# Splitting three folded weight pieces on GpSimd instead of VectorE in an attention and two-layer feed-forward kernel

## The edit

For pieces 2, 3 and 4 ScalarE copies the bank unrounded to SBUF, to one half of the tile AB, which block 0 does not use otherwise. GpSimd then writes the rounded half with a copy, and the low half with a subtraction. TensorE waits for ScalarE's raw copy before it makes the next piece, and for GpSimd's low half before `up1` reads the piece. Pieces 1, 5, 6 and 7 are split as before. FOLD_AT names the slots in which the pieces are made; they are those of before.

```diff
     assert sum(PIECES) == J and J // 2 in PIECE_AT and all(CT * n * P == 512 for n in PIECES)
+    BY_POOL = 2, 3, 4
+    FOLD_AT = None, 0, 2, 4, 6, 8, 10, 12
     QUARTER, UNIT = J * C // 4, J * C // 8
...
         fold_made, fold_hi, fold_lo = map(sem, ("fold_made", "fold_hi", "fold_lo"))
+        fold_raw, pool_fold_hi, pool_fold_lo = map(sem, ("fold_raw", "pool_fold_hi", "pool_fold_lo"))
         first_made, first_hi, first_lo = map(sem, ("first_made", "first_hi", "first_lo"))
...
             return slice(PIECE_AT[n] * P, (PIECE_AT[n] + PIECES[n]) * P)
+        def by_pool(n):
+            return sum(1 for x in BY_POOL if x <= n)
+        def raw_piece(n):
+            return AB[:, n % 2, :].rearrange("p (c w) -> p c w", c=CT)
...
+            def fold_split(n):
+                k = by_pool(n)
+                pool.wait_ge(fold_raw, k)
+                nc.gpsimd.tensor_copy(wf_hi[:, :, columns(n)], raw_piece(n)).then_inc(pool_fold_hi, 1)
+                pool.wait_ge(pool_fold_hi, k)
+                low_half(wf_lo[:, :, columns(n)], raw_piece(n), wf_hi[:, :, columns(n)]).then_inc(pool_fold_lo, 1)
             pool.wait_ge(square_rows_summed, 1)
...
                         product_0(1, 0)
+                    if first and j - 1 in FOLD_AT and FOLD_AT.index(j - 1) in BY_POOL:
+                        fold_split(FOLD_AT.index(j - 1))
                     if exists(t) and not q_by_vector(t, j):
...
                     pe.wait_ge(w1_in[1], 16)
-                if n >= 2:
-                    pe.wait_ge(fold_lo, n - 1)
+                if n - 1 in BY_POOL:
+                    pe.wait_ge(fold_raw, by_pool(n - 1))
+                elif n >= 2:
+                    pe.wait_ge(fold_lo, n - 1 - by_pool(n - 1))
                 else:
...
                     elif isinstance(t, int) and t == 0 and j in PIECE_AT:
-                        pe.wait_ge(fold_lo, PIECE_AT.index(j))
+                        n = PIECE_AT.index(j)
+                        if n in BY_POOL:
+                            pe.wait_ge(pool_fold_lo, by_pool(n))
+                        else:
+                            pe.wait_ge(fold_lo, n - by_pool(n))
                     done = split_product(h1(t, j), wf_hi[:, c, cols], wf_lo[:, c, cols],
...
                     if j == 0:
-                        pe.wait_ge(fold_lo, len(PIECES) - 1)
+                        pe.wait_ge(fold_lo, len(PIECES) - 1 - len(BY_POOL))
                     if j % 2 == 0:
...
                             fold_first(1, 1)
-                        if isinstance(t, int) and t == 0 and j in PIECE_AT[:-1]:
-                            fold(PIECE_AT.index(j) + 1)
+                        if isinstance(t, int) and t == 0 and j in FOLD_AT:
+                            fold(FOLD_AT.index(j))
                     if not second_of_2 and (x := stage(t, j - LAG_DOWN1)):
...
                 act.wait_ge(fold_made, n)
-                nc.scalar.activation(wf_hi[:, :, columns(n)], folded, ACT.Copy).then_inc(fold_hi, 1)
+                if n in BY_POOL:
+                    if by_pool(n) > 2:
+                        act.wait_ge(pool_fold_lo, by_pool(n) - 2)
+                    nc.scalar.activation(raw_piece(n), folded, ACT.Copy).then_inc(fold_raw, 1)
+                else:
+                    nc.scalar.activation(wf_hi[:, :, columns(n)], folded, ACT.Copy).then_inc(fold_hi, 1)
...
                         yT_split(t - 1)
-                    if isinstance(t, int) and t == 0 and j - 1 in PIECE_AT[:-1]:
-                        fold_split(PIECE_AT.index(j - 1) + 1)
+                    if isinstance(t, int) and t == 0 and j - 1 in FOLD_AT:
+                        fold_split(FOLD_AT.index(j - 1))
                     if u2:
...
             def fold_split(n):
-                dve.wait_ge(fold_hi, n)
+                dve.wait_ge(fold_hi, n - by_pool(n))
                 nc.vector.tensor_tensor(wf_lo[:, :, columns(n)], folded, wf_hi[:, :, columns(n)].bitcast(fp32),
...
                         rest(0, at - LAG_REST_0)
-                    if first and j - 1 in PIECE_AT[:-1]:
-                        fold_split(PIECE_AT.index(j - 1) + 1)
+                    if first and j - 1 in FOLD_AT and FOLD_AT.index(j - 1) not in BY_POOL:
+                        fold_split(FOLD_AT.index(j - 1))
                     if j in V_AT and exists(t) and exists(t + 1) and not first:
```

## The computation

```python
qn = q / (norm(q, axis=1) + 1e-6);  kn = k / (norm(k, axis=1) + 1e-6)
s = kn.T @ qn / tau                       # 256 x 256
a = exp(s - s.max(-1));  a /= a.sum(-1) + 1e-9
x = v @ a                                 # 6016 x 256

h = x @ w_in                              # 256 -> 2048
P = a0 + a1*h + a2*h**2 + a3*h**3
Q = 1 + |b0|*|h| + |b1|*h**2
x = (P / (Q + 1e-6)) @ w_out              # 2048 -> 256

h = x @ w_in2
out = (h * clip(h + 3, 0, 6) / 6) @ w_out2
```

## The kernel as it stood

| | before |
|---|---|
| time, median of 3 runs | 1106.9 us (1106.87 to 1107.74) |
| profiled execution: its time, one of the three runs | 1106.87 to 1107.74 us |
| profiled execution: its span | 1105.1 us |
| TensorE (PE) busy | 1094.8 us, 99% |
| VectorE (DVE) busy | 895.3 us, 81% |
| ScalarE (ACT) busy | 866.2 us, 78% |
| GpSimd (POOL) busy | 779.6 us, 71% |
| chain that ended last, by engine | PE 92%, DVE 5%, ACT 1% |
| granted TensorE clock | 9 tenths or more in every slice |

### Profiler output for the unedited kernel

One profiled execution on the slowest core, in us unless ns is written; L12 is line 12 of the kernel. 1 busy time (PEld: TensorE's weight loads), 2 busy tenths in 40 slices (PEclk: granted clock), 3 DMA queues, 4 the chain that ended last, 5 costly groups with the idle time before them and its releaser, 6 DMA issues.

```text
span 1105.1 us, 15700 instructions
## 1 busy us (share of the span) xinstructions
PE 1094.8 (99%) x4966; PEld 914.9 (83%) x4966; DVE 895.3 (81%) x1288; ACT 866.2 (78%) x1461; POOL 779.6 (71%) x624
## 2 busy tenths in 40 slices
PE   9999999999999999999999999999999999999998
PEld 8877688888888888888888888888888888888888
DVE  6799988888888888788788788788888888877742
ACT  6799888877877877777787787788777787777744
POOL 0469799777777777677677777777767767776653
PEclk9999999999999999999999999999999999999999
DMA  9950010010011011011011011001001001001010
GB/s 347 295 167 1 1 20 1 0 29 11 1 20 20 1 20 20 1 19 19 0 19 19 1 20 20 1 7 33 1 1 23 12 1 20 0 2 20 1 20 15
DMA packets 105472, 33.92 MB, mean 31 GB/s; under 512 B 92982, under 2 KB 98742, under 8 KB 105398
## 3 DMA queue, kind: packets, MB, share of 16 engines
q1 hardware_dynamic: 104960, 32.65, 11.9%
q10 hardware_dynamic: 438, 0.39, 0.1%
HBM read 26.87 MB, written 6.16 MB: 30 GB/s over the span
## 4 chain that ended last, share of the span: by engine, by line
PE 92%; DVE 5%; issue 1%; ACT 1%; DMA 0%; POOL 0%; SPq 0%; DVEq 0%; ACTq 0%
PE H L486 15%; PE H L488 15%; PE H L487 15%; PE OP L487 7%; PE OP L488 7%; PE OP L486 7%; PE YP L486 7%; PE YP L488 7%; PE YP L487 7%; PE OP L517 3%; DVE H L1030 1%; DVE T L1023 1%; DVE g_hi L1038 1%; DVE SQ L1045 1%; PE OP L686 1%
## 5 line engine op out<-in xcount | busy, mean ns | idle before, releaser
L431 POOL TENSOR_TENSOR SQ<-SQ,AB 128x512 f32<-128x512 f32 (+1 forms) x174 | 224.0, 1288 | 239.4 <-ACT SQ L820 239.4
L445 POOL TENSOR_TENSOR g_lo<-R,g_hi 128x512 fp32r<-128x512 f32 (+1 forms) x191 | 243.5, 1275 | 23.7 <-ACT g_hi L852 22.6
L437 POOL TENSOR_TENSOR g_lo<-SQ,Y 128x512 fp32r<-128x512 f32 (+1 forms) x192 | 247.7, 1290 | 12.7 <-DVE SQ L1073 12.6
L818 ACT ACTIVATE AB<-H,absb 128x512 f32<-128x512 f32 (+1 forms) x174 | 118.2, 680 | 138.2 <-PE H L488 138.1
L1023 DVE TENSOR_TENSOR T<-T,H 128x512 f32<-128x512 f32 (+1 forms) x192 | 128.9, 672 | 75.9 <-ACT T L826 75.5
L1038 DVE SCALAR_TENSOR_TENSOR g_hi<-H,coef,Y 128x512 fp32r<-128x512 f32 (+1 forms) x192 | 141.5, 737 | 60.0 <-ACT Y L839 59.4
L486 PE MATMUL H<-vT_hi,wf_hi 128*128 128x512 f32 (+1 forms) x384 | 149.3, 389 | 3.4 <-DVE wf_lo L989 1.8
L1079 DVE SCALAR_TENSOR_TENSOR R<-R,H 128x512 f32<-128x512 f32 (+1 forms) x192 | 128.1, 667 | 29.6 <-ACT R L845 28.1
L845 ACT ACTIVATE R<-H 128x512 f32<-128x512 f32 (+1 forms) x192 | 113.5, 591 | 48.0 <-PE H L488 48.0
L486 PE MATMUL YP<-g_hi,wd_hi 128*128 128x512 f32 (+1 forms) x384 | 149.3, 389 | 1.7 <-POOL g_lo L437 1.7
L1030 DVE SCALAR_TENSOR_TENSOR H<-T,coef,H 128x512 f32<-128x512 f32 (+1 forms) x192 | 143.0, 745 | 6.8
(11 more groups left out here) (124 smaller groups left out, 2075.3 us busy)
## 6 DMA issues: line engine op xcount, KB each, us to landing
qk<-in_q SPq DMA_DIRECT2D x22, 256.0 KB, 5.6
qk<-in_k SPq DMA_DIRECT2D x22, 256.0 KB, 6.2
out<-o_tok SPq DMA_DIRECT2D x88, 64.0 KB, 1.9
v_blocks<-in_v SPq DMA_DIRECT2D x80, 64.0 KB, 2.4
wd_raw<-in_moe_w_out SPq DMA_DIRECT2D x8, 512.0 KB, 9.6
wu_raw<-in_moe_w_in SPq DMA_DIRECT2D x4, 512.0 KB, 9.4
w_raw_a<-in_moe_w_in SPq DMA_DIRECT2D x2, 1024.0 KB, 7.9
v_blocks<-in_v SPq DMA_DIRECT2D x1, 512.0 KB, 7.0
```

The source lines that it names most:

```text
L431: nc.gpsimd.tensor_tensor(SQ[:, j % 4, 0:w], SQ[:, j % 4, 0:w], AB[:, j % 2, 0:w], ALU.add)\
L437: nc.gpsimd.tensor_tensor(g1_lo[:, j % 4, 0:w], SQ[:, j % 4, 0:w], Y[:, j % 2, 0:w], ALU.mult)\
L445: nc.gpsimd.tensor_tensor(g2_lo[:, j % 4, 0:w], R[:, j % 2, 0:w], g2_hi[:, j % 4, 0:w].bitcast(fp32), ALU.subtract).then_inc(g2_lo_done, 1)
```

## Measured

The kernel now needs 1.2% more time.

| | before | after |
|---|---|---|
| time, median of 4 runs each | 1107.32 us (1106.87 to 1107.74) | 1119.87 us (1119.25 to 1120.12) |
| ratio, 95% interval | | 1.0116 (1.0104 to 1.0128) |
| profiled execution: its own time | one of 1106.87 to 1107.74 us | 1120.07 us |
| profiled execution: its span | 1105.1 us | 1118.3 us |
| TensorE busy | 1094.8 us, 99% | 1099.1 us, 98% |

The account below looks back on a forecast made before the run. In block 0 it took VectorE as the fullest engine, with TensorE waiting for pieces' low halves. Delays of 4.2 + 6.4 = 10.6 us on 1106.9 gave 1117.5 us, range 1113.5 to 1121.

Parts of the forecast that it names:

- Piece 2's delay: Block 0, piece 2's first chunk: low half ready near 70.9 us instead of 66.7, so TensorE starts 4.2 us later.
- The loop of 10.5 us: Block 0, pieces 3 and 4: some 10.5 us between piece starts instead of 7.3, adding 3.2 us twice.
- Nothing wins it back: After block 0's delays: TensorE needs nearly its whole time for the later work, so the 10.6 us stay.
- The clock: TensorE when idle: it may also lose granted clock; given no size and left to the range.
- VectorE's relief: Block 0: pieces ready in time, 1.06 us wait gone, shorter VectorE slots worth about 0.5 us a pair; 1105 us, chance 0.05.

## Review

### Why the prediction was right, and which terms were off

The forecast was 1117.5 us, 10.6 us slower, in a range of 1113.5 to 1121; measured were 1119.87 us, 12.5 us slower. The mechanism was the one forecast. The centre was too low by about 2 us, because it held nothing for the clock; a first delay that was forecast 0.7 us too long hid part of that.

**The main cause.** Pieces 2, 3 and 4 reach TensorE late because GpSimd's split stands behind `quotient_lo` and `product_0`, two operations that hang on VectorE's results for earlier chunks. VectorE in turn gets to those only after TensorE's chunk that was held up: the four engines wait for one another in a ring, and one turn of it took 11.8 and 11.0 us where the starts of two pieces had been 7.3 us apart. With the same GpSimd work moved ahead of the two operations the kernel took 1109.62 us, 3.1 us over the kernel before instead of 12.5; with only the wait added and no work at all, it already took 6.7 us more.

**Piece 2's delay: right in kind, a little large.** The sum had the piece ready at 70.9 us and TensorE 4.2 us late. It was ready at 68.85 + 1.27 = 70.12, and TensorE started at 70.27, 3.5 us late. GpSimd's copy, estimated at 0.9 us, took 0.61, and `product_0` ahead of it ended at 68.22 us and not at 68.69, since GpSimd's work already ran 0.4 us earlier in this execution. The subtraction took the 1.27 us that had been set down. The Trainium skill, "GPSIMD Engine Reference", section 4.1 "Engine selection", has GpSimd about twice as slow as VectorE with two inputs and "roughly line-rate" with one; the trace agrees for two inputs (1.27 us against 0.68). For one input it has GpSimd's 0.61 us, and no copy of this size on VectorE to compare with.

**The loop of 10.5 us: right, with two small errors that cancel.** The sum put 10.5 us between the starts of two pieces, where there had been 7.3: 5.0 from TensorE's start to the end of VectorE's `horner_1`, then `rest`, `quotient_lo`, `product_0` and 2.2 for the split. With TensorE's clock kept full by otherwise useless matmuls, the distances of the piece starts were 10.44 and 10.43 us. The first part took 5.2 us (70.02 to 75.24), and the split 2.0 (78.43 to 80.40). The two turns cost 2 x (10.4 - 7.3) = 6.2 us, where 6.4 were in the sum. First delay and turns give 3.5 + 6.2 = 9.7 us; the kernel with the clock kept was 10.3 us over the kernel before.

**Nothing wins it back: right.** Behind piece 5 the starts lay 7.3 and 7.5 us apart, as before, and the piece starts' whole delay of 13.1 us (piece 5 started at 102.02 us instead of 88.94) is the difference of the spans, 13.2.

**The clock: left to the range, and the term that was missing.** The sum held nothing for it. TensorE stood idle for 4.95, 2.95 and 1.90 us, and behind each of the three waits part of its work ran at half the clock: a fold in 3.52 us of records instead of 1.89, stretches with 0.77, 0.76 and 0.87 granted. Keeping the clock brought the kernel from 1119.87 to 1116.80 us, by 3.1 us directly and by 2.3 us if each is set against its own runs of the kernel before. That is the part that the centre of the forecast missed, while the first delay came out 0.7 us shorter than forecast. With it, 9.7 us of delay and turns become 12.0 to 12.8, around the 12.5 measured. It counts because the slow matmuls lay in the ring itself: the slow chunk behind piece 2 took 2.69 us (70.27 to 72.96) where it takes 1.50 at the full clock (70.02 to 71.52, clock kept), and ScalarE waited for its end.

**VectorE's relief: no gain seen.** The forecast's way to a faster kernel rested on GpSimd being in time and VectorE's shorter slots counting for 0.5 us a pair. Even with GpSimd's split put first, so that TensorE waited only 0.20, 0.38 and 1.65 us, the kernel was 3.1 us slower than before. The same GpSimd work as pure addition, with VectorE's subtractions kept, cost 3.3 us: the two cannot be told apart. No run took the subtractions off VectorE and changed nothing else, so the relief's own worth is not measured. In that part of block 0 TensorE has 7.3 us of work in each pair of slots (busy 7.00 of 7 us from 73 to 80 and from 80 to 87), so a faster VectorE could have gained little there, while GpSimd, full from 80 to 87 us, passed the 1.9 us added there on whole.

The load alone (3.3 us) and the wait alone (6.7 us, some of it clock) make 10.0, where the changed kernel lost 12.5. A likely reason, not shown by a run of its own: as mere load the three splits cost 0.5, 0.5 and 1.9 us, since GpSimd had idle gaps, but inside the ring each of them lengthens TensorE's wait in full. 3 x 1.9 = 5.7 us on top of 6.7 would be 12.4, an estimate.

### What to carry to other kernels

Before moving an operation to a less busy engine, look at what stands ahead of it in that engine's order, and at what those operations wait for: the engine was 71% busy over the kernel and still delivered 3.5 us late, because two operations in front of it hung on others. If the consumer of the result also feeds those others, the delay is paid again in each turn, and the length of the turn against the slots it may take gives the cost. Put the piece that a full TensorE waits for first: here that alone brought the loss from 12.5 to 3.1 us. Count as an extra the slow clock that may follow an idle gap of TensorE; here it was 2 to 3 us behind three gaps.

### What the runs showed of the hardware

- Short gaps can cost clock as well: behind an idle time of 1.90 us TensorE's matmuls began at the full rate (0.23 us apart) and fell to half of it within 0.9 us, in the middle of a chunk (93.08 to about 94.0, then 0.43 us apart until the fold). So the slow work need not begin with the first matmul after a gap, and a gap's cost is not read from its own length alone: in the kernel with nothing but the wait added, an idle time of 1.89 us (before 88.42) left the clock at 1.00, and so did one of 1.65 us in the kernel with the split put first.
- A slow stretch need not cost anything. In the profile of the kernel with the split put first, a fold of piece 2 at 61.79 us, ahead of all that differs from the changed kernel, ran slow (3.41 us of records instead of 1.89; granted clock 0.72 from 60 to 66 us) behind a wait of 1.77 us for VectorE. Piece 2's first chunk nevertheless started 6.39 us behind that fold's start, where the kernel before, at a full clock, took 6.38. That execution took 1110.74 us, the longest of its eight, with a median of 1109.62; it was already 1.4 us late when that fold began, after VectorE had waited 0.91 us for a transfer of tokens. So differences of about 1 us in single executions of these kernels can come from when the tokens land.
- GpSimd's cast of 128x512 from float32 to the rounded format took 0.61 us, its two-input subtraction 1.27 us, and VectorE's subtraction out of PSUM 0.68 us.
